# Three transposes of h placed between the last output products of a slot, in a kernel of top-k attention and two gated layers

## The edit

From slot 13 on (`n > OLD * PR`) the three transposes stand behind output products 4, 6 and 7 (of 0 to 8) of `send`, not behind product 8. The waits for the multiplication and for the bank that the transposes write stand ahead of the first of them, behind product 4. The send behind the last slot is treated alike.

```diff
-                    tr = nc.tensor.transpose(ps_b[:, c * P:(c + 1) * P], h_sb[:, c * P:(c + 1) * P], ident[:])
-                tr.then_inc(pe_h, 1)
+                    h_turn(u, c)
+
+            def h_turn(u, c):
+                tr = nc.tensor.transpose(ps_b[:, c * P:(c + 1) * P], h_sb[:, c * P:(c + 1) * P], ident[:])
+                if c == FC - 1:
+                    tr.then_inc(pe_h, 1)
...
-            def send(u):
+            TURN_BEHIND = (4, 6, 7)
+
+            def send(u, turned=None):
...
-                    mm.then_inc(pe_w, 1)
+                        if j == 2:
+                            mm.then_inc(pe_w, 1)
+                        if turned is not None and 3 * i + j in TURN_BEHIND:
+                            if 3 * i + j == TURN_BEHIND[0]:
+                                pe.wait_ge(po_h, turned + 1)
+                                pe.wait_ge(ac_b, copied(turned))
+                            h_turn(turned, TURN_BEHIND.index(3 * i + j))
...
-                if sent_of(n) is not None:
+                if n > OLD * PR:
+                    send(sent_of(n), u)
+                elif sent_of(n) is not None:
                     send(sent_of(n))
-                if n > OLD * PR:
-                    h_transpose(u)
...
-            send(NP - 2)
-            h_transpose(NP - 1)
+            send(NP - 2, NP - 1)
```

## What the kernel has to compute

```python
# attention: B=2, H=8, S=576, D=64
scores = scale * q @ k.T
kth    = np.partition(scores, -32, axis=-1)[..., -32:-31]
attn   = softmax(where(scores >= kth, scores, -1e9))
x      = (attn @ v) laid out as 1152 tokens x 512

# second step: w_a, w_b are 512 x 1536, w_out is 1536 x 512
h  = (x @ w_a) * (x @ w_b)
x2 = h @ w_out

# third step: 4 experts, 512 -> 1024 -> 512
out = sum over e of p[:, e:e+1] * (np.maximum(x2 @ w1[e], 0) @ w2[e])
```

## Baseline

| what | value |
|---|---|
| median of three runs | 792.77 us |
| profiled execution's own time | 796.38 us |
| its span | 794.5 us |
| TensorE busy over the span | 776.7 us (98%) |
| VectorE, ScalarE, GpSimd busy | 565.2, 443.8, 396.2 us |
| granted TensorE clock, mean | 0.991 |
| 250 to 300 us: TensorE, VectorE, ScalarE, GpSimd busy | 50.00, 49.61, 40.29, 34.72 us |
| 350 to 395 us: the same | 45.00, 28.75, 31.02, 25.22 us |
| 395 to 430 us: the same | 33.92, 18.61, 17.57, 12.73 us |
| the three transposes (line 663) | 108, a median of 272 ns each |
| the multiplication on GpSimd (line 1629) | 36, a median of 1016 ns each |

### One profiled run, no edit

The page is one execution under the profiler, slowest core; times in us unless marked ns, Lnnn a source line. Parts: engine busy times, 40 slices in busy tenths (PEclk is TensorE's granted clock), DMA queues, the critical chain, the costliest instruction groups (busy, mean ns, idle before and its releaser), DMA issues.

```text
span 794.5 us, 14269 instructions
## 1 busy us (share of the span) xinstructions
PE 776.7 (98%) x5148; PEld 685.5 (86%) x5148; DVE 565.2 (71%) x1153; ACT 443.8 (56%) x878; POOL 396.2 (50%) x351
## 2 busy tenths in 40 slices
PE   7899999999999999999999999999999999999998
PEld 5677788888888888889988989899989998989997
DVE  6899999999999999996447745554347443473423
ACT  5798887888778877887555413432234322342210
POOL 5878875676667666767343113652046501563100
PEclk8899999999999999999999999999999999999999
DMA  8760678444655765547684003200212001300101
GB/s 292 301 210 26 251 249 274 168 157 162 233 184 203 242 210 182 204 150 246 230 265 131 1 27 107 71 10 1 77 57 80 1 27 54 100 34 1 54 1 66
DMA packets 56725, 105.99 MB, mean 133 GB/s; under 512 B 5968, under 2 KB 30288, under 8 KB 56656
## 3 DMA queue, kind: packets, MB, share of 16 engines
q1 hardware_dynamic: 56512, 105.02, 39.3%
q10 hardware_dynamic: 144, 0.07, 0.0%
HBM read 90.52 MB, written 14.55 MB: 132 GB/s over the span
## 4 chain that ended last, share of the span: by engine, by line
PE 87%; DVE 4%; POOL 3%; DMA 2%; ACT 2%; issue 1%; SPq 0%; ACTq 0%; POOLq 0%; DVEq 0%
PE ps L881 23%; PE ps L814 21%; PE ps L709 17%; PE ps L694 9%; PE ps L654 5%; PE ps L623 4%; PE ps L587 3%; PE ps L663 1%; DMA w_raw<-moe_w_a_in 1%; POOL p_sb L1598 1%; DMA wo<-wo_d 1%; DVE m L1346 1%; DVE work L1352 1%; PE ps L701 1%; PE ps L715 0%
## 5 line engine op out<-in xcount | busy, mean ns | idle before, releaser
L1346 DVE MAX8 m<-work 128x8 f32<-128x576 f32 x216 | 153.2, 749 | 0.0
L814 PE MATMUL ps<-x_hi,w_hi 128*128 128x256 f32 (+1 forms) x448 | 132.7, 296 | 0.2
L1696 POOL TENSOR_TENSOR u_sb<-u_sb,p_sb 128x256 f32<-128x256 f32 (+1 forms) x32 | 31.6, 989 | 161.0 <-DVE u_sb L1481 161.0
L881 PE MATMUL ps<-w_hi,h_lo 128*128 128x512 f32 x286 | 111.8, 391 | 0.0
L881 PE MATMUL ps<-w_lo,h_hi 128*128 128x512 f32 x286 | 111.6, 390 | 0.0
L881 PE MATMUL ps<-w_hi,h_hi 128*128 128x512 f32 x286 | 111.6, 390 | 0.0
L1352 DVE MATCH_REPLACE8 work<-m,work 128x576 f32<-128x576 f32 x144 | 106.5, 745 | 0.0
L1598 POOL TENSOR_TENSOR p_sb<-s_sb,p_sb 128x576 f32<-128x576 f32 x60 | 84.6, 1431 | 41.5 <-ACT p_sb L951 41.5
L1488 DVE TENSOR_TENSOR c_sb<-ps,p_sb 128x256 f32<-128x256 f32 (+1 forms) x32 | 14.7, 458 | 119.2 <-PE ps L814 119.2
L814 PEld LDWEIGHTS ps<-x_hi,w_hi 128*128 128x128 f32 x448 | 84.4, 188 | 2.0 <-DVE u_sb L1468 0.3
L1112 ACT ACTIVATE h_hi<-c_sb 128x256 fp32r<-128x256 f32 (+1 forms) x32 | 14.2, 444 | 119.2 <-DVE c_sb L1488 119.2
(11 more groups left out here) (161 smaller groups left out, 2060.0 us busy)
## 6 DMA issues: line engine op xcount, KB each, us to landing
wo<-wo_d SPq DMA_DIRECT2D x96, 512.0 KB, 4.9
w_raw<-moe_w_in SPq DMA_DIRECT2D x32, 256.0 KB, 3.2
w_raw<-moe_w_in SPq DMA_DIRECT2D x16, 512.0 KB, 4.8
wo_d<-wo SPq DMA_DIRECT2D x12, 512.0 KB, 4.2
s_d<-s_ahead SPq DMA_DIRECT2D x6, 576.0 KB, 7.3
s_late<-s_d SPq DMA_DIRECT2D x6, 576.0 KB, 6.9
w_raw<-moe_w_a_in SPq DMA_DIRECT2D x4, 768.0 KB, 8.2
w_raw<-moe_w_b_in SPq DMA_DIRECT2D x4, 768.0 KB, 5.9
```

Of the source, the lines that this page charges most:

```text
L814: mm = nc.tensor.matmul(ps[:, bank, 0:NH[g]], w, x, start=first and c == n == 0, stop=last and c == HK - 1 and n == 2, skip_group_check=True)
L881: mm = nc.tensor.matmul(ps[:, DOWN_BANKS[j], 0:DM], h[:, f, tok], w[:, f, :], start=m == f == n == 0, stop=m == (FM - 2 if e == E - 1 and ...
L1346: nc.vector.max(m8[:, par, i, 8 * r:8 * r + 8], work[:, i, :]).then_inc(ve_top, 1)
```

## On the chip

The edit cost 1.2% of the run time.

The kernel with the change takes 803.86 us (median of five runs, 802.85 to 804.53), against 793.31 us for five runs of the kernel before beside it. The ratio is 1.0115 with a 95% interval of 1.0096 to 1.0134: slower by some 9 us. The two medians lie 10.55 us apart, but the runs of the kernel before spread from 791.86 to 796.71 us; the text goes by the ratio, which makes 9.1 us of 793.31.

A forecast was written before the change was run, and what follows sets the result against it. The prediction took TensorE to bound the stretch where the change acts. Losses of 3.5 us behind slot 37 and 0.9 us in slots without scores made 4.4 us, taken as 4.2 for possible absorption: 797.0 us, range 794.7 to 799.0.

The forecast's parts named there:

- The order by itself should bring nothing: In `send`, a transpose between two long products leaves the next product's load uncovered: three times 0.11 us, as before.
- the rival by which the loads hide behind long products: Transposes cost 0.06 us each, 29 units save 4.4 us, cancelling the stalls: 792.8 us; chances: faster 0.06, same 0.10.
- The four sends behind slot 37 lose 0.88 us each, 3.5 us in all: Slots 38 to 40 and behind the last: the first transpose waits for the multiplication, 0.88 us late, on TensorE's path.
- In slots without scores a delay suffered once is slack in the next such slot, so all of them together cost 0.9 us: There the multiplication follows VectorE, not TensorE, and ends 0.9 us late; counted once for all such slots, about 0.9 us.
- Some of it may be absorbed where TensorE waits for the attention weights: Existing TensorE waits for the attention weights may absorb some of the 4.4 us loss, so 4.2 us was taken.
- The predicted way: The whole kernel gets slower, chance 0.84, against 0.10 for the same and 0.06 for faster.

## Afterwards

### Why the prediction was wrong in size

The forecast was 797.0 us, some 4 us more than before; measured were 803.86 us, some 9 us more. The main cause is the wait for the multiplication of h, which stands ahead of four output products that don't need it. With that wait alone put behind product 4, and every transpose left behind product 8, the kernel took 804.12 us, 1.0125 times the kernel before; the change itself took 803.86 us, 1.0115 times. TensorE takes its instructions in order, so in twelve of the 29 sends four products that were ready waited for about 0.8 us each time. The Trainium skill, "TensorE: Matmul & The Clock Gate", section "The mechanism", says of matmuls: "strict FIFO, no reordering". The trace agrees: in the last of the twelve sends a product that followed its neighbour by 0.23 us before starts 0.8 us later, right behind the first transpose.

- *The order by itself should bring nothing: right.* With the transposes between the products only in the 17 sends where the multiplication is done in time, the kernel took 0.9994 times the time before (0.9981 to 1.0008). Between two products a transpose still takes 0.11 to 0.13 us, the time that the next weight load can't hide. So the rival by which the loads hide behind long products, and 29 units save 0.15 us each, is out: the 17 sends saved 0.32 us in all.
- *The four sends behind slot 37 lose 0.88 us each, 3.5 us in all: right in kind, a little too large.* With the new order in those four alone, the time from the send of slot 37 to the last send grew by 3.12 us, 0.78 each. The prediction had the first transpose start 0.20 us behind the multiplication's end, 0.14 of it for a weight load; it starts 0.06 us behind (417.79 to 417.85 us), and its load, which can't hide there, costs another 0.06.
- *In slots without scores a delay suffered once is slack in the next such slot, so all of them together cost 0.9 us: wrong, and this is the step that failed.* The new order in those eight slots alone made the stretch from the send of slot 13 to the last send 6.17 us longer, and the kernel took 1.0087 times the time before. The prediction took the multiplication to follow VectorE, because VectorE was busy for 49.61 of 50 us. It follows TensorE: the transposes of the attention weights in slot 23 hand their result to ScalarE and free the buffer that it writes for slot 24, ScalarE feeds two subtractions on GpSimd, and the multiplication stands behind them. It starts 5.40 us behind those transposes, both before the change (249.65 to 255.05 us) and after it (250.46 to 255.86), while before the change VectorE's part was ready 0.48 to 1.22 us before ScalarE took it up in each of the eight slots; so a TensorE that is late makes its own next multiplication late. There is no slack to be earned: eight slots paid 0.77 us on average each.
- *Some of it may be absorbed where TensorE waits for the attention weights: too small to matter.* The longest block of such transposes before the change, in slot 30, took 1.39 us where most took 1.03, so there were only a few tenths of a microsecond to give back.

The sum closes: 6.17 us and 3.12 us, less 0.32 us gained in the other 17 sends, make 8.97 us. With the whole change the same stretch grew by 8.90 us in the trace, and by the ratio of the runs the kernel took 9.1 us more. The predicted way was right and so was the wait behind it; two thirds of the time come from the term that was counted once and should have been counted in each of the eight slots.

### What to carry to other kernels

Before a delay on one engine is counted once, follow the awaited instruction back along its own engine's order, until it ends at an engine that the delay leaves alone or comes back to the delayed one; in the second case the delay is paid in every round. An engine that is busy all the time doesn't prove that it sets the pace: look at the distance in time between the suspected start of the loop and its end, in several rounds. A wait in an in-order queue belongs as late as its first reader allows; work that is moved between independent instructions to hide something takes its waits along, and holds up everything behind them.

### What was not expected of the hardware

That a transpose between two long products still costs its step was expected, and it holds: its own load is covered by the product ahead, but the time returns behind it. When a transpose starts, the next load has only begun, and the step from one load to the next stays at 0.11 to 0.13 us, whether a transpose or a product of 512 columns comes next. In the 17 sends in time the new order saved 0.32 us in all, 0.02 us each.

Not expected was how little the first transpose's own load costs where it can't hide. The prediction took the 0.14 us of its record. In the trace after the change, from the start of the first transpose to product 6 it is 0.34 us in the 17 sends where the load lay under product 4, and 0.39 to 0.40 us in the twelve where it had to wait for the multiplication: some 0.06 us.
